# Attention in twelve steps per quad, one beside each up product; the high-part cast on ScalarE, the diagonal sums on TensorE, the down product three slots late

### What does this kernel compute?

```python
# recurrent attention: B, H, S, D = 4, 8, 768, 48
for t in range(S):
    y[:, :, t] = einsum('bhd,bhde->bhe', r[t], state + einsum('bhd,bhe->bhde', u * k[t], v[t]))
    state = w[t][..., None] * state + einsum('bhd,bhe->bhde', k[t], v[t])
# first MLP, 3072 tokens, d_model 384, d_ff 2048
h = x @ w_in;  g = h * cos(h);  x = g @ w_out
# soft mixture of experts: 32 slots of 8 experts
logits = x @ phi
d = softmax(logits, over tokens);  slot_input = d.T @ x
slot_out[e] = relu(slot_input[e] @ w1[e]) @ w2[e]
out = softmax(logits, over slots) @ slot_out
```

### What does the change do?

- **Twelve steps.** Each quad has steps 0 to 11. In steady tiles quad 0 of tile T starts nine slots into tile T-2 and quad 1 in slot 1 of tile T-1, so that the starts are 8 slots apart and hardly a slot has two steps with much work. Tile 1's steps have a table of their own, `SECOND_SLOTS`; its first four steps of quad 0 stand before slot 0 of tile 0. VectorE's parts: 0 scans, 2 bounds and scale, 3 prefix scan, 4 product with r, 6 triangle of chunks 0 and 1 (behind the gate), 7 the diagonal (behind the gate), 9 states and triangle of chunk 2, 10 release of A (ahead of the angle). TensorE's: 4 transposes, 5 first products, 7 diagonal sums, 8 last products and state sums, 10 output.
- **Diagonal.** GpSimd makes one product r·k by channel (`rk`, 128x768) where it made two by token. TensorE multiplies it by `u_cols` (six matmuls of 2 columns, step 7) behind the flag sum, in the same bank; VectorE writes all twelve diagonals by one predicated copy of 128x1536, and the verdict is one reduction. Loads of r and k by token, and the product with `ub`, go.
- **Cast.** `g_hi` is written by ScalarE (`high`), one slot later, between `turns` and the sine. `turns` is written into `ang` itself. There are three `g_hi` and `g_lo` instead of two, and LAG is 3.
- **Order of TensorE.** Up product, down product, then attention and router.
- **Less per quad.** The state product of chunk 0 goes where no state is carried, the last state sum where none is handed on; the scale factors take two instructions instead of five. The softmax normalization of seven tiles is done once, behind the last tile (`divide`), and TensorE's transposes of `c_all` wait for it, ahead of the last three down products. Router steps start in slot 2.
- **Loads.** `load_quad(T + 1, q)` now waits for A of tile T and stands ahead of `move_y(T, q)`.

```diff
-LAG = 2
+LAG = 3
 SLOTS = NF
-RING = 2
-QUAD_SLOT = [0, 6]
+RING = 3
+QUAD_SLOT = [-7, 1]
+QUAD_STEPS = 12
+SECOND_SLOTS = [[-2, -2, -1, -1, 0, 1, 2, 3, 4, 5, 6, 7], [1, 5, 3, 4, 7, 8, 9, 10, 10, 11, 12, 13]]
...
-USES = ["flag", "kt0", "kt1", "a01h0", "a01h1", "a2h0", "a2h1", "yp0", "yp1"]
+USES = ["kt0", "kt1", "a01h0", "a01h1", "flag", "a2h0", "a2h1", "yp0", "yp1"]
...
-POST_SLOT = 4
+POST_SLOT = 2
...
+def slot_of(T, q, step):
+    return SECOND_SLOTS[q][step] if T == 1 else (T - 1) * SLOTS + QUAD_SLOT[q] + step
...
+def carries(T):
+    return T % 2 == 1
...
             for T in range(NT - 1):
                 for q in range(QUADS):
+                    load_quad(T + 1, q)
                     move_y(T, q)
-                    load_quad(T + 1, q)
                     load_tokens(T + 1, q)
...
             def diagonal(T, q, step):
-                if step == 0:
-                    wait(pool, rk_in, T - 1, 32 * QUADS, 32 * (q + 1))
-                    reading_product(T, q, r_tok, k_tok)
+                if step == 5:
+                    wait(pool, kr_in[q], T - 1, 32, 32)
+                    reading_product(T, q)
...
+            def reading_product(T, q):
+                wait(pool, diag_made, T, QUADS, q)
+                g.tensor_tensor(rk[:, :], rT[q][:, :], kT[q][:, :], ALU.mult).then_inc(rk_done, 1)
...
+            def high(T, f):
+                wait(act, g_done, T, NF, f + 1)
+                wait(act, y_step, T, NF, f + 1 - RING)
+                a.copy(g_hi[(T * NF + f) % RING][:, :], ang[f % 2][:, :]).then_inc(ghi_done, 1)
...
+                    for T, q, step in quads_at(mid, slot):
+                        attention_out(T, q, step)
+                    mlp(mid, slot)
+                    if slot:
+                        high(mid, slot - 1)
...
+                if step == 7:
+                    j = use_of(q, "flag")
+                    bank = take(T, j)
+                    wait(pe, flag_done, T, QUADS, q + 1)
+                    t.matmul(bank[0:1, 0:FLAGS], ones[:, 0:1], flags[q][:, :], start=True, stop=True, skip_group_check=True)
+                    diagonal(T, q, bank, DIAG_AT).then_inc(ab_full[bank_of(j)], 1)
+                    pe.sem_inc(diag_made, 1)
...
+                if step == 8:
+                    js, last = products(T, q, "a2", (2,))
+                    sums = state_sums(T, q, [ab[bank_of(j)] for j in js])
...
+                if step == 10:
                     general_sums(T, q, ab)
...
+            def diagonal(T, q, bank, at):
+                wait(pe, rk_done, T, QUADS, q + 1)
...
+                for c in range(CH):
+                    for pp in range(PAIRS):
+                        m = 2 * (c * PAIRS + pp)
+                        last = t.matmul(bank[:, at + m:at + m + 2], rk[:, pp * TT + c * P:pp * TT + (c + 1) * P], u_cols[:, q, pp, :],
+                                        start=True, stop=True, skip_group_check=True)
...
-                    if mid is not None:
-                        mlp(mid, slot)
...
+                    mlp(mid, slot)
+                    mlp_down(mid, slot - LAG)
+                    for T, q, step in quads_at(mid, slot):
+                        attention(T, q, step)
                     if late is not None:
                         post(late, slot - POST_SLOT)
-                    if mid is not None:
-                        mlp_down(mid, slot - LAG)
...
+                v.scalar_tensor_tensor(sigma[q][:, :], ptot[q][:, :], P_LEAST, ptot[q][:, :], ALU.is_lt, ALU.max).then_inc(chain, nth(own))
...
                 if step == 2:
+                    scale(T, q, seed)
+                    bounds(q)
+                if step == 3:
+                    prefix(T, q, seed)
+                if step == 4:
+                    reading(T, q)
+                if step == 9:
+                    was_read(dve, T, use_of(q, "flag"))
...
+            def attention_late(T, q, step):
+                if step == 7:
...
+                    v.copy_predicated(
+                        A[:, :, :, :, :].rearrange("p h c a n -> p h (c a) n"),
+                        ident[:, :].bitcast(I32).rearrange("p (a b n) -> p a b n", a=1, b=1).broadcast_to([P, 2, CHUNKS, P]),
+                        ab[b][:, DIAG_AT:DIAG_AT + 2 * CHUNKS].rearrange("p (m h a) -> p h m a", h=2, a=1).broadcast_to([P, 2, CHUNKS, P]))\
+                     .then_inc(ab_read[b], 1)
...
+            def settle(T, q, step):
+                if step == 10:
...
+                    general_path(T, q, ab, A, seed)
                     dve.sem_inc(a_done, 1)
...
-                    v.tensor_copy(g_hi[f % RING][:, :], ang[f % 2][:, :]).then_inc(ghi_done, 1)
...
+                    for T, q, step in quads_at(mid, slot):
+                        settle(T, q, step)
+                    angle(mid, slot)
...
-            pe.wait_ge(post_done, NT - 1)
+            pe.wait_ge(c_ready, 1)
             for m in range(4):
                 last = chunks_to_rows(m, ab[0], m)
...
+            def divide(chunks, chain_, done):
+                n = chunks.stop - chunks.start
+                v.tensor_reduce(csum[:, 0:n], c_all[:, chunks, :], X, ALU.add).then_inc(chain_, 1)
...
+            dve.wait_ge(exp_done, 3 * (NT - 1))
+            divide(slice(0, (NT - 1) * CH), c_early, c_ready)
```

More of the change, by code:

```diff
@@ L217, in build @@
         k_end = sb("k_end", [P, COLS], where=body)
-        r_end = sb("r_end", [P, COLS], where=body)
+        r_end = [sb(f"r_end{q}", [P, COLS], where=body) for q in range(QUADS)]
         k_end_tok = sb("k_end_tok", [P, PAIRS, CH, P], where=body)
@@ L608, in _ @@
             first_tile()
-            for T in range(NT - 1):
-                tile_steps(T + 1, T)
-            tile_steps(None, NT - 1)
+            for slot in range(FIRST_SLOT, 0):
+                for T, q, step in quads_at(0, slot):
+                    diagonal(T, q, step)
+            for T in range(NT):
+                tile_steps(T)
+            low(NT - 1, NF - 1)
             pool.wait_ge(y_step, NT * NF)
@@ L771, in _ @@
             x_out(0, X_OUT_SLOT)
+            for slot in range(FIRST_SLOT, 0):
+                for T, q, step in quads_at(0, slot):
+                    attention(T, q, step)
             for T in range(NT):
-                tile_steps(T + 1 if T < NT - 1 else None, T, T - 1 if T else None)
+                tile_steps(T, T - 1 if T else None)
+            high(NT - 1, NF - 1)
             act.wait_ge(ct_full, 1)
@@ L830, in attention @@
             def attention(T, q, step):
-                if step == 2:
-                    j = use_of(q, "flag")
-                    bank = take(T, j)
-                    wait(pe, flag_done, T, QUADS, q + 1)
-                    t.matmul(bank[0:1, 0:2], ones[:, 0:1], flags[:, :], start=True, stop=True).then_inc(ab_full[bank_of(j)], 1)
-                if step == 3:
+                if step == 4:
                     wait(pe, k_end_done, T, QUADS, q + 1)
@@ L861, in attention @@
-                if step == 6:
+                if step == 7:
[5 more added lines that the diff above has]
+                    pe.sem_inc(diag_made, 1)
+                if step == 5:
+                    wait(pe, ends_done, T, QUADS, q + 1)
+                    js, last = products(T, q, "a01", (0, 1))
+                    for hh in range(2):
+                        last[hh].then_inc(ab_full[bank_of(js[hh])], 1)
@@ L889, in state_sums @@
                 last = [None, None]
-                for c, (side, col) in enumerate(KV_AT):
+                for c, (side, col) in enumerate(KV_AT[:CH - 1] if carries(T) else KV_AT):
                     for pp in range(PAIRS):
@@ new lines, in next_state @@
+            def next_state(T, q, c):
+                before = states_by(T, q) - (CH - 1 if carries(T) else CH)
+                side, col = KV_AT[c]
+                b = bank_of(use_of(q, f"a2h{side}"))
+                sums = ab[b][:, col:col + PAIRS * D].rearrange("p (a n) -> p a n", n=D)
+                if c:
+                    dve.wait_ge(state_done, before + c)
+                if c == 0 and not carries(T):
+                    v.tensor_copy(state[:, q, 1, :, :], sums).then_inc(state_done, 1)
+                    return
+                if c == 0 and T == 1:
+                    dve.wait_ge(first_state[q], CH)
+                for pp in range(PAIRS):
+                    last = v.scalar_tensor_tensor(state[:, q, (c + 1) % CH, pp, :], state[:, q, c, pp, :],
+                                                  ptot[q][:, pp * CH + c:pp * CH + c + 1], sums[:, pp, :], ALU.mult, ALU.add)
+                last.then_inc(state_done, 1)
```

483 lines of the change are left out of this document (212 added, 271 removed).

### What did one profiled run look like?

The page is one execution under the profiler, slowest core; times in us unless marked ns, Lnnn a source line. Parts: engine busy times, 40 slices in busy tenths (PEclk is TensorE's granted clock), DMA queues, the critical chain, the costliest instruction groups (busy, mean ns, idle before and its releaser), DMA issues.

```text
span 707.1 us, 12771 instructions
## 1 busy us (share of the span) xinstructions
PE 602.1 (85%) x4719; PEld 532.1 (75%) x4719; DVE 501.3 (71%) x1262; ACT 325.4 (46%) x712; POOL 224.8 (32%) x195
## 2 busy tenths in 40 slices
PE   1637878979998999899988999799989999997894
PEld 1526767969887888788877889698878889986263
DVE  8837897497949895889579876978497955443223
ACT  1545533534563546454644464345634465563112
POOL 3243553334224331433243423342143312222000
PEclk9967999999999999999999999999999999999798
DMA  9963013310421041214031133104310007986248
GB/s 318 326 194 117 9 43 115 108 51 7 153 100 57 2 157 32 80 47 135 24 106 51 37 122 107 51 9 149 108 50 2 18 18 274 390 320 209 68 169 268
DMA packets 47463, 81.39 MB, mean 115 GB/s; under 512 B 4256, under 2 KB 29984, under 8 KB 47392
## 3 DMA queue, kind: packets, MB, share of 16 engines
q1 hardware_dynamic: 47392, 80.48, 33.8%
HBM read 71.02 MB, written 4.72 MB: 107 GB/s over the span
## 4 chain that ended last, share of the span: by engine, by line
PE 57%; DVE 24%; ACT 8%; issue 5%; DMA 3%; SPq 1%; DVEq 0%; POOL 0%; ACTq 0%; POOLq 0%
PE yb L1020 20%; PE hb L1005 18%; DVE zs L1243 4%; PE ab L855 3%; DVE ang L1476 3%; PE ab L880 3%; PE ab L874 3%; DVE r_end L1279 2%; DVE ang L1484 2%; DVE A L1319 2%; DMA over_att<-w_dram 2%; PE ab L893 1%; DVE tmp L1260 1%; ACT turns L716 1%; ACT L740 1%
## 5 line engine op out<-in xcount | busy, mean ns | idle before, releaser
L595 POOL TENSOR_TENSOR g_lo<-ang,g_hi 128x384 fp32r<-128x384 f32 x128 | 132.1, 1032 | 387.6 <-DVE g_hi L1489 387.6
L1005 PE MATMUL hb<-x_hi,win 128*128 128x384 f32 x768 | 220.9, 342 | 34.6 <-DVE ang L1484 22.1
L1020 PE MATMUL yb<-wout,g_hi 128*128 128x384 f32 x768 | 207.4, 351 | 1.2 <-POOL g_lo L595 1.2
L1005 PEld LDWEIGHTS hb<-x_hi,win 128*128 128x128 f32 x768 | 142.6, 190 | 43.1 <-DVE ang L1484 27.9
L722 ACT ACTIVATE ang<-ang 128x384 f32<-128x384 f32 x128 | 67.2, 525 | 171.0 <-DVE ang L1476 170.9
L1020 PEld LDWEIGHTS yb<-wout,g_hi 128*128 128x128 f32 x768 | 134.7, 190 | 12.6 <-issue 7.2
L1020 PE MATMUL yb<-wout,g_lo 128*128 128x384 f32 x384 | 130.1, 339 | 0.0
L1005 PE MATMUL hb<-x_lo,win 128*128 128x384 f32 x384 | 129.7, 338 | 0.0
L716 ACT ACTIVATE turns<-hb 128x384 int32<-128x384 f32 x128 | 62.8, 491 | 116.0 <-PE hb L1005 115.9
L1476 DVE SCALAR_TENSOR_TENSOR ang<-turns,hb 128x384 f32<-128x384 int32 x128 | 70.6, 552 | 62.7 <-ACT turns L716 62.3
L1484 DVE SCALAR_TENSOR_TENSOR ang<-ang,hb 128x384 f32<-128x384 f32 x128 | 70.0, 547 | 46.6 <-ACT ang L724 46.6
(11 more groups left out here) (248 smaller groups left out, 720.9 us busy)
## 6 DMA issues: line engine op xcount, KB each, us to landing
over_att<-w_dram SPq DMA_DIRECT2D x8, 1536.0 KB, 12.7
zs<-zs_dram SPq DMA_DIRECT2D x16, 384.0 KB, 3.6
zp<-zp_dram SPq DMA_DIRECT2D x16, 384.0 KB, 3.9
kT<-k_by_channel_dram SPq DMA_DIRECT2D x16, 384.0 KB, 5.0
rT<-r_by_channel_dram SPq DMA_DIRECT2D x16, 384.0 KB, 6.1
over_win<-w_dram SPq DMA_DIRECT2D x4, 1536.0 KB, 12.4
over_wout<-w_dram SPq DMA_DIRECT2D x4, 1536.0 KB, 8.3
r_tok<-r_by_token_dram SPq DMA_DIRECT2D x16, 288.0 KB, 5.6
```

What stands on the lines that cost most here:

```text
L595: g.tensor_tensor(g_lo[f % RING][:, :], ang[f % 2][:, :], g_hi[f % RING][:, :].bitcast(F32), ALU.subtract).then_inc(glo_done, 1)
L1005: last = t.matmul(hb[f % 2][:, 0:TT], win[:, f, w, k, :], x[:, k, :], start=(n == 0), stop=(n == 3 * DK - 1))
L1020: last = t.matmul(yb[c][:, 0:DM], gx[f % RING][:, c * P:(c + 1) * P], wout[:, f, w, :], start=(f == 0 and n == 0), stop=(f == NF - 1 and n ...
```

### How fast was the old version?

| | us |
|---|---|
| three runs: median (lowest to highest) | 706.64 (704.84 to 707.95) |
| the profiled execution, its own time | 708.85 |
| its span, first to last instruction | 707.1 |
| TensorE busy / VectorE / ScalarE / GpSimd | 602.1 / 501.3 / 325.4 / 224.8 |
| mean granted TensorE clock, as a share of 2.4 GHz | 0.971 |

### What was expected?

TensorE was taken to bound, with 6.25 us idle per steady tile. Savings of 15.3 (steady tiles), 5.3 (tile 6), 1.0 (tile 7), 2.5 (start), 2.4 (tile 0), less 2.5 (end), made 24.0: 683 us, range 662 to 702.

### What happened to the run time?

| | before | changed |
|---|---|---|
| median (lowest to highest), us | 707.05 (704.84 to 707.95) | 672.61 (671.28 to 672.91) |
| span of the profiled execution | 707.1 | 671.1 |
| TensorE / VectorE / ScalarE / GpSimd busy | 602.1 / 501.3 / 325.4 / 224.8 | 612.7 / 413.2 / 375.6 / 210.6 |

The account below looks back on a forecast made before the run.

Parts of the forecast that it names:

- Steady tile: Tiles 1 to 5: 72.0 us forecast against 75.06, from 68.81 + 2.9 - 0.78 + 1.1.
- Waits that stay: TensorE in a steady tile: some 1.1 us of waits remain, 0.4 to 0.5 in slot 0 and 0.6 in slot 11.
- edge in slots 1, 3, 9 and 11: Four places in a steady tile where the forecast had under 0.3 us to spare before TensorE waits.
- Busy time: TensorE per steady tile: 68.81 us before, +2.9 for diagonal sums, -0.78 for products left out.
- Diagonal copy: VectorE's predicated copy of 1536 elements per quad: 1.9 us, by 1.14 ns per element; 2.7 if read more slowly.
- first rival: Diagonal copy as new wait: each us above 1.9 costs 1 at quad 0; at 5 us, 721 us; chance 0.06.
- The cast: Cast on ScalarE, 513 ns against 360 on VectorE: costs nothing; up to 0.5 us per slot if a late gate uncovered it.
- Second rival: Slots 1, 3, 9, 11 fall on the wrong side or ScalarE casts late: 2.5 us more per tile, 700 us; chance 0.17.
- Third rival: TensorE's waits vanish and a diagonal pass costs 0.079 us: 1.1 + 1.0 less per tile, 668 us; chance 0.17.
- Start: Stage before tile 0, 55.55 us: 2.5 less, bounds -5 and +2; the DMA into x_raw landing near 49.5.
- Tile 0: First tile, 78.73 us before: busy 69.0 plus idle 7.3 gives 76.3, so 2.4 less.
- End: After the last up product, 9.78 us before: 12.3, +2.5, as transposes wait for normalization and three down products follow.

### Why was the prediction right, and where it was off?

- **The bound.** Right: TensorE bounds, and the idle time was the only thing that placement could give. It gave all of it.
- **Steady tile, 72.0 against 69.5.** The mechanism held and two terms were too high. *Waits that stay*, 1.1, were 0: each edge in slots 1, 3, 9 and 11 fell on the right side. The copy's edges can be read off the doubled copy: from start to start, 1.9 us more cost 1.9 at quad 0 and 0.9 at quad 1. So quad 0, where the forecast had a wait of 0.4 to 0.5, had just no margin, and quad 1 had 1.0 us (forecast 0.7). *Busy time*, 70.9, was 69.3 to 69.6. The sum started from 68.81 of busy time as if it were all work. A record of a matmul of 384 columns lasts 0.34 us while the next starts 0.17 behind it; at each of the eight waits of the tile before, the last record runs out alone, up to 0.17 us that counts as busy, 1.3 at most. By the distances from start to start it is about 1.1: 0.16 at each of the four waits between two such matmuls, and 0.09 to 0.2 at the other four, where the next instruction would have started later anyway. The sums, 2.7 per tile by the doubled ones and not 2.9, give 0.2, and about 0.2 of the 1.5 us stay open. No run tested the 1.1 by themselves; in the doubled copy two waits ahead of attention products raised the tile's busy time by 0.04 only (69.33 against 69.29).
- **Diagonal copy.** Right, 1.88 us, and so was the first rival's slope of 1 us per us.
- **The cast.** Right that it costs nothing on ScalarE in steady tiles, where TensorE never waits. What it would have cost where it was, 6.4 us, was not worked out.
- **Second rival (queues stay tied).** It did not happen. The kernels with one part undone come nearest to it, 679 to 691 us: order and lag decide whether the queues stay tied.
- **Third rival (TensorE all but full), 668.** For steady tiles this is what happened, by its first half (no waits), while the cheap pass of 0.079 did not: a pass took 0.11, between the bounds of 0.079 and 0.133. So 672.6 is 4.6 from this rival and 10.4 from the forecast. The range held, but the amount was not foreseen.
- **Tiles 6 and 7**, 69.6 and 55.3 forecast, 67.7 and 54.3 measured: the same two terms.
- **Start**, -2.5 forecast, -1.5 measured. The transfer into `x_raw` landed at 51.1, not 49.5. The step that failed reckoned its landing from VectorE's shorter list and did not price the 1.5 MB of loads now queued ahead of it: with y first it landed at 48.1. VectorE's list behind it cost another 1.9 us, and GpSimd's hold on that list was real: six scans took 8.05 us beside its splits and 2.0 without them.
- **Tile 0**, 76.3 forecast and 76.4 measured, right for partly wrong reasons: its idle time was 8.1 (forecast 7.3), the wait of quad 1 for the copy 2.9 (2.4), and the stretches at half clock were not in the sum. That the errors cancel is luck.
- **End**, +2.5 forecast, +2.9 measured, by the chain as forecast.
- **Tail**, nothing forecast, +2.2. Its first steps ran at a lower clock (0.66 against 0.78 while `yb` L1211 is made, 8.2 us against 6.9) and a weight transfer behind them took 11.7 us against 10.8. In the runs the tail went from 55.7 to 59.4 without any edit to it, so this was not traced further.

### What carries over to other kernels?

When one engine is full by the count of its own work, first ask which instruction of another stands between two of its own, not how busy that other engine is: two instructions of 1.9 us more per tile, on an engine with 21 us free, cost 2.8. Moving work to an engine where it runs slower pays if it leaves the path, but it must be moved together with the lag and the order that hide it; undone singly, these cost 6, 14 and 18 us here. And look at the seams last: a wait put ahead of work that does not need it (end), a transfer queued behind 1.5 MB (start) and two steps in one slot (tile 0) held another 14.6 us.

### What did the hardware show that was not expected?

- TensorE's clock fell although it was busy without a pause: behind 2.77 us of matmuls with two moving columns it was granted at 0.50 for the next stretch, behind 1.4 us of them, in steady tiles, it was not. The Trainium skill ("TensorE: Matmul & The Clock Gate", Part 1) says that activity releases the throttle. By the record this stretch was all activity, so, if the rule holds, a busy record is not a safe measure of it. No run varied the number of columns by itself.
- Taking 2.7 us of waits out of tile 0 gave 5.4: the other half had been paid in busy time at a lower mean clock (0.90 against 0.95). The half clock had begun ahead of the longest of these waits, not behind it.
- An operation of GpSimd on two SBUF operands held up VectorE's operations on two SBUF operands until it ended: a scan of 0.39 us took 3.3 and 3.6 beside splits of 3.6 and 3.5, and a six-element `sigma` 1.75 beside a `k_end` of 1.80. The Trainium skill ("SBUF — State Buffer", SBUF: two separate sides) calls it an exclusive lock for instructions with two SBUF inputs, and the run without the splits agrees. Copies with PSUM data and the gate, whose second operand lies in PSUM, kept their 0.45 and 0.55 us beside `g_lo`.
